# Attention values in two groups per chunk instead of three

## What was changed

The twelve value matmuls of a chunk are issued in two groups of six instead of three of four. The groups stand in steps 1 and 4 of the next chunk instead of 1, 3 and 5; the order of the matmuls among themselves stays. (A pair is the matmuls of both heads on one block of keys: a group had two pairs and has three.)

```diff
         def values(c, part):
...
-            for kt in (2 * part, 2 * part + 1):
+            for kt in range(3 * part, 3 * part + 3):
                 for side in range(2):
                     last = pe.matmul(out_ps[c % 2][D * side:D * side + D, 0:HS],
                                      v_sb[:, (2 * pair + side) % 4, kt, :], p_turned[:, c % 2, side, kt, :],
                                      start=(kt == 0), stop=(kt == QT - 1))
-            if part == 2:
+            if part == 1:
                 last.then_inc(out_ready if c < CHUNKS - 1 else shared.values_done, 1)
...
             if n + 2 < STEPS:
                 scores(n + 2)
-            if w >= 1 and i in (1, 3, 5):
-                values(w - 1, i // 2)
+            if w >= 1 and i in (1, 4):
+                values(w - 1, i // 3)
             turn(n)
...
         values(CHUNKS - 1, 0)
         values(CHUNKS - 1, 1)
-        values(CHUNKS - 1, 2)
```

## What the kernel has to compute

```python
mask = q_bucket[:, :, :, None] == k_bucket[:, :, None, :]      # hash buckets from the signs of q @ proj, k @ proj
scores = np.where(mask, scale * np.matmul(q, k.transpose(0, 1, 3, 2)), -1000000000.0)
attn = np.exp(scores - np.max(scores, axis=-1, keepdims=True))
attn = attn / (np.sum(attn, axis=-1, keepdims=True) + 1e-09)
x = np.matmul(attn, v)                     # batch 2, 8 heads, 768 positions, 64 wide
...
# then a dense layer with a Mish-like gate, then eight experts with a normalised routing table
```

## Where the time went without the edit

| what | value |
|---|---|
| median of three runs | 1517.63 us (1517.48 to 1517.8) |
| profiled execution: its time, its span | 1517.95 us, 1516.2 us |
| granted TensorE clock, mean | 0.998 |
| TensorE, VectorE, ScalarE, GpSimd busy, of the span | 99%, 46%, 37%, 37% |
| busy in 139 to 165 us (26 us of attention): TensorE, VectorE, ScalarE | 26.00, 18.01, 19.30 us |
| chain of waits, share of TensorE | 98% |
| TensorE in a step without values: transposes, four score matmuls | 0.66 us, 0.17 us each |
| ScalarE: exponential and its read, left copy, spread, copy of reciprocals | 0.93 + 0.19, 0.49, 0.51, 0.47 us |

### Profiler output for the unedited kernel

How to read it: one execution, slowest core, us unless ns; L and a number is a source line. 1 busy time by engine, 2 the same in 40 slices (tenths; PEclk the granted TensorE clock), 3 DMA queues, 4 the chain that set the end, 5 groups by cost and what they waited for, 6 DMA issues and landing times.

```text
span 1516.2 us, 19783 instructions
## 1 busy us (share of the span) xinstructions
PE 1504.1 (99%) x7737; PEld 1301.0 (86%) x7737; DVE 704.9 (46%) x1248; ACT 555.7 (37%) x1031; POOL 561.5 (37%) x419
## 2 busy tenths in 40 slices
PE   7999999999999999999999999999999999999999
PEld 7777777888888888899889998899889998899888
DVE  7677774111122367644444544445444444444444
ACT  6776776444454332234222232222322312223221
POOL 5553554444443434324043151431523315224040
PEclk9999999999999999999999999999999999999999
DMA  4232222322321201011010110101101101011011
GB/s 160 79 99 96 79 77 90 119 97 95 96 95 50 66 7 56 1 56 49 8 56 1 56 57 0 56 8 49 56 1 56 33 24 56 1 56 49 8 37 62
DMA packets 36061, 83.21 MB, mean 55 GB/s; under 512 B 4288, under 2 KB 6464, under 8 KB 35968
## 3 DMA queue, kind: packets, MB, share of 16 engines
q1 hardware_dynamic: 35968, 81.94, 16.8%
HBM read 74.65 MB, written 3.15 MB: 51 GB/s over the span
## 4 chain that ended last, share of the span: by engine, by line
PE 98%; DVE 1%; POOL 0%; DMA 0%; ACT 0%; issue 0%; SPq 0%; ACTq 0%
PE ps L1011 12%; PE ps L1012 12%; PE ps L1010 11%; PE wide_ps L942 10%; PE wide_ps L944 10%; PE wide_ps L943 10%; PE ps L312 5%; PE ps L327 5%; PE wide_ps L599 3%; PE ps L652 3%; PE wide_ps L598 3%; PE ps L651 3%; PE wide_ps L600 3%; PE ps L653 3%; PE wide_ps L279 2%; PE wide_ps L280 2%
## 5 line engine op out<-in xcount | busy, mean ns | idle before, releaser
L1012 PE MATMUL ps<-w_lo,ge_hi 128*128 128x512 f32 x768 | 300.2, 391 | 0.0
L1011 PE MATMUL ps<-w_hi,ge_lo 128*128 128x512 f32 x768 | 300.0, 391 | 0.0
L1010 PE MATMUL ps<-w_hi,ge_hi 128*128 128x512 f32 x768 | 299.5, 390 | 0.0
L889 POOL TENSOR_TENSOR w_lo<-stage_a,w_hi 128x512 fp32r<-128x512 f32 x64 | 63.6, 1014 | 513.7 <-ACT w_hi L1099 513.7
L1282 DVE SCALAR_TENSOR_TENSOR out_sb<-ps,route,out_sb 128x512 f32<-128x512 f32 x168 | 126.1, 751 | 228.4 <-PE ps L1012 228.4
L1139 ACT ACTIVATE ge_hi<-c 128x384 fp32r<-128x384 f32 x192 | 96.9, 525 | 296.6 <-DVE c L1244 166.9
L1012 PEld LDWEIGHTS ps<-w_lo,ge_hi 128*128 128x128 f32 x768 | 144.1, 188 | 30.3
L1011 PEld LDWEIGHTS ps<-w_hi,ge_lo 128*128 128x128 f32 x768 | 144.2, 188 | 28.6
L1010 PEld LDWEIGHTS ps<-w_hi,ge_hi 128*128 128x128 f32 x768 | 144.3, 188 | 28.3
L942 PE MATMUL wide_ps<-xa_hi,w_hi 128*128 128x384 f32 x448 | 150.6, 336 | 1.0 <-DVE u L1227 0.5
L944 PE MATMUL wide_ps<-xa_hi,w_lo 128*128 128x384 f32 x448 | 150.1, 335 | 0.0
(11 more groups left out here) (162 smaller groups left out, 2988.0 us busy)
## 6 DMA issues: line engine op xcount, KB each, us to landing
staged<-slices SPq DMA_DIRECT2D x44, 512.0 KB, 3.6
stage_a<-slices SPq DMA_DIRECT2D x32, 512.0 KB, 5.2
stage_b<-slices SPq DMA_DIRECT2D x64, 256.0 KB, 2.8
q_raw<-q_t SPq DMA_DIRECT2D x16, 384.0 KB, 3.1
k_raw<-k_t SPq DMA_DIRECT2D x16, 384.0 KB, 4.6
v_sb<-v_p SPq DMA_DIRECT2D x16, 192.0 KB, 2.6
out<-out_sb SPq DMA_DIRECT2D x12, 256.0 KB, 2.0
q_mask<-q_st SPq DMA_DIRECT2D x14, 192.0 KB, 3.7
```

The source lines that it names most:

```text
L1010: pe.matmul(bank, ge_hi[:, f, rows], w2_hi[:, f, :], start=(f == 0), stop=False)
L1011: pe.matmul(bank, ge_lo[:, f, rows], w2_hi[:, f, :], start=False, stop=False)
L1012: last = pe.matmul(bank, ge_hi[:, f, rows], w2_lo[:, f, :], start=False, stop=(f == 3))
```

## Expected

TensorE was taken to bound the kernel in the attention stage. Saved groups -4.6, waits in odd chunks 7.8 and 1.5, steps without values 3: about +8 us, 1525.5 us, range 1518 to 1531.

## Measured

Slower: a run takes 0.61% more time than it did.

The changed kernel takes 1527.28 us (median of six runs, 1525.98 to 1528.04) against 1517.63 us: ratio 1.0061, 95% interval 1.0051 to 1.0071. It is slower by 9.6 us.

The account below looks back on a forecast made before the run.

Parts of the forecast that it names:

- a group costs 0.30 us beside its matmuls: Value matmuls in attention: each group costs TensorE 0.30 us besides its matmuls; fifteen chunks lose one group each, 4.6 us saved.
- the transposes of step 3 come 1.3 us late in six chunks: Odd chunks 3 to 13: without values TensorE waits 1.3 us for ScalarE's left copy behind x_hi and q_mask, 7.8 us.
- the same wait is 0.5 us in chunk 1 and 1.0 in chunk 15: Fourth step's transposes: chunk 1, without x_hi, pays about 0.5 us; chunk 15, without q_mask, about 1.0.
- two steps without values in a row: 2.7 us of TensorE against about 2.8 for two ScalarE rounds: 0.15 us at 22 places, 3 us.
- The sum: Whole kernel: -4.6 + 7.8 + 1.5 + 3 = about +8 us, 1525.5 us; chance of slower 0.85.
- The way to the other side: ScalarE runs ahead, x_hi and q_mask do not hold the copy: 1514 us; chance of faster 0.08.

## Afterwards

### Why the prediction was right

**The cause.** The change made the kernel 9.6 us slower because it took the value matmuls away from ahead of the transposes of step 3, the fourth of a chunk's six steps (0 to 5). In odd chunks these transposes wait until ScalarE has copied the left one of their two PSUM banks (the left copy), and it does so only after an exponential, `x_hi` (0.83 us, the rounding of a finished pair of heads) and two `q_mask` operations (1.75 us, for the next pair); the values had filled this wait, and now TensorE, which before had no wait listed in attention from 42 us on, starts them 1.43 us late in each of six chunks: 8.6 us. Chunks 1 and 15 add 1.6, short waits elsewhere about 3, and the fewer groups save only 4.4. Three runs show it: with `x_hi` and one `q_mask` operation queued behind later copies, and the two groups of six left in their new places, the kernel took 1519.77 us instead of 1527.28; with ScalarE's order untouched and the second group of six put back ahead of step 3's transposes it took 1520.32; with the three groups of four kept, and the middle one alone moved from step 3 to step 4, it took 1529.29 us where the kernel before, measured beside it, took 1517.83.

**That a group costs 0.30 us beside its matmuls, and 4.6 us are saved.** Right (15 x 0.30 is 4.5). It had been worked out from groups of four and of twelve; the new group of six takes 2.09 us in the chain of waits. The transposes behind a group take 0.81 there instead of 0.66, so a group costs 2.09 + 0.15 = 2.24. Two of them are 4.48, three of the old ones 3 x (1.44 + 0.15) = 4.77: 0.29 us per chunk, 4.4 in all. The Trainium skill, page TensorEngine Tiling (Array Packing), section Key Properties, says that changing the tiling mode, not just the tile, drains TensorE. The trace agrees with that, though no run here tells the change of mode from another cause: the values write 64 columns for each head, scores and transposes 128, and the timeline of TensorE's weight loads in the changed kernel has them idle for 0.60 us ahead of the transposes that follow values, where behind scores that wait for nothing there is no gap:

```profile
194.08 0.14 PEld L327 LDWEIGHTS ps<-p_turned,v_sb 128*64 128x64 f32 x2 [0.18 <-issue]
194.82 0.31 PEld L312 LDWEIGHTS ps<-ident,prob 128*128 128x128 f32 x3 [0.60 <-issue]
```

**That the transposes of step 3 come 1.3 us late in six chunks,** the odd ones from 3 to 13, because the left copy stands behind `x_hi` and `q_mask`. Right, a little short: they come 1.43 us late (2.78 us for a step that takes 1.35). The forecast let TensorE start 0.07 us after the copy's end; the trace has 0.14 between the two. The same chunks grew by 1.25 us each (16.08 to 17.33), about the 1.43, and 0.13 at step 0, less the 0.29 saved. Six make 7.5 us. By the sizes of the waits this term is 6 x 1.43 = 8.6 us, where 7.8 were forecast, the largest part of what the forecast was short by.

**That the same wait is 0.5 us in chunk 1 and 1.0 in chunk 15.** Nearly: the steps before step 3 take 2.04 and 2.24 us there, so 0.7 and 0.9. Chunk 1 has no `x_hi` and waits less for it. Chunk 15 is no such plain comparison: it has no `q_mask`, but TensorE also has no key bits to compute there, so it comes to step 3 sooner (step 1 to 2 takes 1.41 us instead of 2.80), and the wait shrinks by less than the 1.75 us that ScalarE saves.

**That two steps without values in a row, in which ScalarE falls behind, cost 0.15 us in 22 places.** Right, in nearly as many places: 0.16 at step 3 of the seven even chunks, 0.13 at step 0 of 14 chunks, so 21 places and 2.9 us. In an even chunk this is just what the dropped group had saved: 13.23 us before, 13.27 after. The part at step 3 is a left copy queued behind the spread of the reciprocals and an exponential, by the timeline; no run moved the spread. The part at step 0 is the left copy queued behind the copy of the reciprocals: with that copy one step earlier in ScalarE's order the step fell from 1.48 to 1.36 us. With three such steps in a row (second group in step 3) it was not 0.15 but 0.43 us, and the kernel took 1520.32 us. There ScalarE's exponential also started 0.18 us late, for it waited for VectorE. A round of ScalarE, copy, exponential and read, takes 1.29 us with nothing else in it (copies at 172.99 and 174.28 us in the changed kernel) and 1.68 with the copy of the reciprocals (178.08 and 179.76), against TensorE's 1.35; that the loss grows with the number of short steps in a row fits this, but only one such row was run.

**The sum.** +8 us forecast, +9.6 measured; the mechanism is the one forecast, and the wait in the six odd chunks was sized a little small. Chunk by chunk the traces give this. From the first transposes of one chunk to those of the next: 6 x 1.25 + 7 x 0.04 = 7.8, and chunk 15, from its first transposes to the last values, grew from 14.27 to 15.24, +1.0. Chunk 1 grew from 16.13 to 17.25, but 0.7 of these 1.1 us are a wait in step 0 for GpSimd's `k_mask`, probably because in this one execution attention had started 2.1 us sooner than in the profile before; about 0.4 is the change's. That makes 9.2 of 9.6 us. What the other 0.4 is stays open. (The whole of attention from its first transposes on grew by 10.1 us between the two profiles, with these 0.7 and 0.3 in chunk 0; less the 2.1 of the early start that is the 8.0 by which the span grew.) Why one execution starts sooner than another isn't known either; the diff touches nothing there.

**The way to the other side** (1514 us) was that ScalarE would run ahead while the first group is longer, so that nothing holds the copy. It did not: its queue of step 1 begins with a copy that needs the transposes of that very step, so ScalarE only stood idle for longer ahead of it, 3.28 us in one odd chunk of the changed kernel and 2.65 in the same chunk of the one before.

### What to carry to other kernels

On an engine that is always busy, work between two others may be what hides a wait for a third engine: before taking it out, ask when the next instruction's inputs and free buffers are there, step by step, and not on average (ScalarE was busy for about three quarters of this stage and its copy still 1.43 us late in one step of twelve). If the time between groups is to be saved, first empty the queue in front of the copy that frees the buffer: work that nobody needs soon goes behind it. Here all that the fewer groups save, 0.29 us a chunk, was paid back by the unevenness that they brought in these runs, even after ScalarE's work had been moved, and the best of these kernels, 1518.60 us, only came level with the one before.

### What the runs showed of the hardware

One wait can lie inside another: VectorE's copy holds the right half of step 3's transposes by 0.32 us in odd chunks once the longer wait for ScalarE is gone, and in the changed kernel no wait of TensorE was listed for it; only the end of that copy in VectorE's own timeline, 190.13 us against the 189.85 at which TensorE could have come, tells it. And a wait ends later than what it waits for: from the end of ScalarE's copy to the first transpose 0.14 us pass, in odd chunks (190.78 to 190.92) as in even ones (173.47 to 173.61).
